# Attention and two MLPs on one core: two buffers for the last keys' values, local values in two transfers

### What is the reference?

```python
q_d, k_d, v_d = (t.reshape(B, H, S // 4, 4, D).mean(axis=3) for t in (q, k, v))
out_up = np.repeat(sm_attn(q_d, k_d, v_d), 4, axis=2)
mask = np.abs(pos[:, None] - pos[None, :]) < 4
out_local = softmax(np.where(mask, scale * q @ k.T, -1e9)) @ v
x = (out_up + out_local).transpose(0, 2, 1, 3).reshape(2304, 512)
h = x @ w_in;  x = (h - np.tanh(h)) @ w_out          # 512 -> 2048 -> 512
out = (sigmoid(x @ w_gate) * (x @ w_val)) @ w_out2   # 512 -> 1536 -> 512
```

### What was edited?

`v_few` gets a second buffer and a second semaphore; its loads go by unit, four before the third unit's q and k and two each at u = 1, 2, 3, 4, 7 and 8. Each unit's `v_win` comes by two transfers of four and five blocks. GpSimd sums group 1 at t = 5 (before: t = 2), group 2 at t = 6 and 9 (before: 5 and 6), group 3 at t = 12 and 13 (before: 9 and 13).

```diff
-        v_few = low.tile("v_few", [P, FACTOR, P])
+        v_few = [room.tile(f"v_few{i}", [P, FACTOR, P]) for i, room in enumerate((low, early))]
...
-        s_vfew = sem("v_few_loaded")
+        s_vfew = [sem(f"v_few_loaded{i}") for i in range(2)]
...
             def load_v(u):
                 wait(sp, s_val, u - 1)
-                sp.dma_start(v_win[u % 2][:, :, :], v_windows[u // PAIRS, u % PAIRS]).then_inc(s_v[u % 2], 16)
-            def load_v_few(k):
-                wait(sp, s_few, 2 * k)
-                for u in range(4 * k, 4 * k + 4):
-                    sp.dma_start(v_few[rows_of(u, 1), :, :].rearrange("p f n -> p (f n)"),
-                                 v_flat[u * P * S + MOST * FACTOR * P:(u + 1) * P * S].rearrange("(p x) -> p x", p=FEW)).then_inc(s_vfew, 16)
+                for part in (slice(0, NW // 2), slice(NW // 2, NW)):
+                    sp.dma_start(v_win[u % 2][:, part, :], v_windows[u // PAIRS, u % PAIRS][:, part, :]).then_inc(s_v[u % 2], 16)
+            def load_v_few(u):
+                if u >= 8:
+                    sp.wait_ge(s_few, 2 * (u // 4 - 1))
+                sp.dma_start(v_few[u // 4 % 2][rows_of(u, 1), :, :].rearrange("p f n -> p (f n)"),
+                             v_flat[u * P * S + MOST * FACTOR * P:(u + 1) * P * S].rearrange("(p x) -> p x", p=FEW)).then_inc(s_vfew[u // 4 % 2], 16)
+            FEW_LOADS = (1, 2, 3, 4, 7, 8)
...
             load_qk(0)
             load_qk(1)
+            for u in range(4):
+                load_v_few(u)
             load_qk(2)
             for u in range(UNITS):
...
-                if u in (0, 1, 3, 7):
-                    load_v_few((0, 1, 3, 7).index(u))
+                if u in FEW_LOADS:
+                    load_v_few(4 + 2 * FEW_LOADS.index(u))
+                    load_v_few(5 + 2 * FEW_LOADS.index(u))
...
-                if t < 3:
-                    few_sums(t - 1)
+                if t == 1:
+                    few_sums(0)
...
                 if t == 5:
-                    few_pairs(2)
+                    few_sums(1)
...
-                if t == 6:
-                    few_fours(2)
...
+                if t == 6:
+                    few_pairs(2)
                 if t == 9:
-                    few_pairs(3)
+                    few_fours(2)
...
+                if t == 12:
+                    few_pairs(3)
...
             def local_values(u):
-                pe.wait_ge(s_v[u % 2], 16 * (u // 2 + 1))
+                pe.wait_ge(s_v[u % 2], 32 * (u // 2 + 1))
```

More of the change, by code:

```diff
@@ L606, in few_pairs @@
             def few_pairs(k):
-                pool.wait_ge(s_vfew, 64 * (k + 1))
-                pool.tensor_tensor(v_few[:, 0:2, :], v_few[:, 0:2, :], v_few[:, 2:4, :], ALU.add).then_inc(s_few, 1)
+                pool.wait_ge(s_vfew[k % 2], 64 * (k // 2 + 1))
+                few = v_few[k % 2]
+                pool.tensor_tensor(few[:, 0:2, :], few[:, 0:2, :], few[:, 2:4, :], ALU.add).then_inc(s_few, 1)
             def few_fours(k):
@@ L613, in few_fours @@
                 pool.wait_ge(s_few, 2 * k + 1)
-                pool.tensor_tensor(v_few_down[k % 2][:, :], v_few[:, 0, :], v_few[:, 1, :], ALU.add).then_inc(s_few, 1)
+                pool.tensor_tensor(v_few_down[k % 2][:, :], v_few[k % 2][:, 0, :], v_few[k % 2][:, 1, :], ALU.add).then_inc(s_few, 1)
             def scale_rows(view, inv, n, width):
```

### What did one profiled run look like?

How to read it: one execution, slowest core, us unless ns; L and a number is a source line. 1 busy time by engine, 2 the same in 40 slices (tenths; PEclk the granted TensorE clock), 3 DMA queues, 4 the chain that set the end, 5 groups by cost and what they waited for, 6 DMA issues and landing times.

```text
span 900.5 us, 15692 instructions
## 1 busy us (share of the span) xinstructions
PE 887.1 (99%) x6088; PEld 834.2 (93%) x6088; DVE 579.2 (64%) x918; ACT 381.4 (42%) x720; POOL 282.0 (31%) x247
## 2 busy tenths in 40 slices
PE   7999999999999999999999999999999999999998
PEld 4877899999999999999999999999999999999997
DVE  7879977568765668566579556576444466444445
ACT  4667964445332334333264544443222243322221
POOL 4779877592030001030136558513100001000000
PEclk9989999999999999999999999999999999999999
DMA  8976587759563545545224877788755555665511
GB/s 229 246 209 191 194 310 278 256 189 406 206 221 146 204 182 186 200 176 210 89 76 175 315 281 281 280 313 341 279 212 210 211 210 210 251 240 210 210 47 70
DMA packets 36169, 197.01 MB, mean 219 GB/s; under 512 B 3744, under 2 KB 5280, under 8 KB 23040
## 3 DMA queue, kind: packets, MB, share of 16 engines
q1 hardware_dynamic: 29872, 162.69, 49.5%
q0 software_dynamic: 4032, 29.36, 8.7%
q10 hardware_dynamic: 2192, 3.97, 1.6%
HBM read 139.90 MB, written 56.10 MB: 218 GB/s over the span
## 4 chain that ended last, share of the span: by engine, by line
PE 96%; DVE 2%; issue 1%; DMA 0%; ACT 0%; POOL 0%; ACTq 0%; DVEq 0%
PE banks L888 48%; PE banks L960 21%; PE banks L1076 17%; PE banks L861 2%; PE banks L833 2%; PE banks L818 1%; PE banks L807 1%; PE banks L879 1%; PE banks L851 1%; PE banks L801 1%; DMA qk<-in_k_dram 0%; PE banks L846 0%; DVE x_all L1542 0%; DVE x_op L1453 0%; PE banks L866 0%
## 5 line engine op out<-in xcount | busy, mean ns | idle before, releaser
L888 PE MATMUL banks<-x_op,pair 128*128 128x384 f32 x1512 | 276.1, 335 | 0.0
L888 PEld LDWEIGHTS banks<-x_op,pair 128*128 128x128 f32 x1512 | 265.1, 188 | 7.2
L960 PE MATMUL banks<-g_parts,mid 128*128 128x384 f32 x1152 | 226.2, 335 | 1.4 <-DVE x_all L1542 1.3
L960 PEld LDWEIGHTS banks<-g_parts,mid 128*128 128x128 f32 x1152 | 201.7, 188 | 3.2 <-DVE x_all L1542 3.1
L888 PE MATMUL banks<-x_op,win 128*128 128x384 f32 x1008 | 201.2, 335 | 0.0
L888 PEld LDWEIGHTS banks<-x_op,win 128*128 128x128 f32 x1008 | 176.8, 188 | 0.4 <-issue 0.4
L1076 PE MATMUL banks<-wout,p_parts 128*128 128x512 f32 x648 | 162.9, 393 | 0.0
L1542 DVE TENSOR_TENSOR x_all<-banks,x_all 128x384 f32<-128x384 f32 x168 | 92.7, 555 | 83.8 <-PE banks L960 83.3
L1076 PEld LDWEIGHTS banks<-wout,p_parts 128*128 128x128 f32 x648 | 120.4, 188 | 20.7
L1660 DVE TENSOR_TENSOR x_all<-banks,x_all 128x512 f32<-128x512 f32 x90 | 62.1, 690 | 112.0 <-PE banks L1076 112.0
L676 POOL DMA_DIRECT2D wout<-kept_out x12 | 6.5, 538 | 211.4 <-PE banks L1076 211.4
(11 more groups left out here) (103 smaller groups left out, 991.9 us busy)
## 6 DMA issues: line engine op xcount, KB each, us to landing
pair<-kept_pair SPq DMA_DIRECT2D x24, 1792.0 KB, 10.3
win<-kept_in SPq DMA_DIRECT2D x16, 1792.0 KB, 7.3
kept_pair<-pair SPq DMA_DIRECT2D x12, 1792.0 KB, 11.8
mid<-kept_mid POOLq DMA_DIRECT2D x16, 1024.0 KB, 5.1
kept_in<-win SPq DMA_DIRECT2D x8, 1792.0 KB, 6.9
wout<-kept_out POOLq DMA_DIRECT2D x12, 1024.0 KB, 11.7
kept_mid<-mid SPq DMA_DIRECT2D x8, 1024.0 KB, 4.9
kept_out<-wout SPq DMA_DIRECT2D x6, 1024.0 KB, 15.8
```

Of the source, the lines that this page charges most:

```text
L888: mm = pe.matmul(bk[:, 0:T], weights[:, w, p - 1, kk, :], x_op[:, p - 1, x, kk, :], start=(first and kk == 0 and a == 0), stop=(last and k ...
L960: mm = pe.matmul(bk[:, 0:T], w[:, wp, f, m * P:(m + 1) * P], g[:, gp, 2 * f + t, :], start=(f == 0 and a == 0), stop=(f == 1 and a == 2))
```

### How long did it take before?

| | |
|---|---|
| median of 3 executions | 897.27 us (897.2, 897.27, 901.22) |
| the profiled execution's own time | 902.25 us |
| its span | 900.5 us |
| TensorE matmuls busy | 887.1 us, 99% of the span |
| VectorE, ScalarE, GpSimd busy | 579.2, 381.4, 282.0 us |
| chain that ended last | TensorE 96%, VectorE 2%, issue 1%, DMA 0% |

### Did it help?

The edit saved 0.5% of the run time.

| | before | after |
|---|---|---|
| median of 20 executions | 899.24 us (896.71 to 903.78) | 895.26 us (894.5 to 896.79) |
| ratio after / before | | 0.995, 95% interval 0.9938 to 0.9961 |
| profiled execution's own time, span | 902.25 us, 900.5 us | 895.53 us, 893.7 us |

The median fell by 4.0 us (899.24 - 895.26), 0.4%; the ratio, 0.995, stands for 0.5%. The times lie closer together: 2.3 us from the lowest to the highest where they were 7.1 us apart. The lowest time fell by 2.2 us (896.71 to 894.5), and of 20 executions nine took over 900 us before and none does now. The three executions shown ahead had their median at 897.27 us; over 20 it is 899.24.

What follows compares the result with a forecast made beforehand. TensorE was taken to bound the attention, the first 112 us, so the direct gain was about 0 us. From 897.3 us, losing the first stop's 3.4 us gave 893.9; the likeliest time was 896.8 us, range 893.2 to 901.4.

Steps and rivals of the forecast that it cites:

- within 0.5%: Whole kernel: the forecast's case of a time within 0.5% of before, chance 0.84; faster by more 0.09, slower by more 0.07.
- GpSimd's 3.7 us of waits are off the path: Attention, two waits near 15 and 22 us: nearly all go, but slack of 0.56 us makes the direct gain about 0.
- TensorE loses its time in stops that no engine causes and in half clock behind them: Attention: stop of 1.61 us at 20.32, a loss of 3.4 us; stop of 1.62 us at 47.95, 5.0 us with slow clock.
- Fewer bunched transfers may move or remove the first stop: Attention, stop at 20.32 us: removal gives 897.3 - 3.4 = 893.9 us, chance about a fourth; else 896.8 us.
- The quicker executions lack the second stop: Attention, stop at 47.95 us costing 5.0 us: taken to be in longer executions like the profiled 902.25 us, not quicker ones.
- More transfers would bring the second stop into most executions: Attention: 256 KB more before the third q and k and twice the local values' transfers give 901.2 us, the strongest slower case.

### Why was the prediction right, and where it was short?

The change gives the last keys' values a second buffer, spreads their loads, and brings each unit's local values by two transfers. The time fell within the forecast range of 893.2 to 901.4 us, 1.5 us under the likeliest 896.8, and at the edge of "within 0.5%": the ratio is 0.995. Part of that is luck: the base was about 2 us too low and the gain 3.5 us too small, and the two partly cancel.

**The main cause.** TensorE's code came late, in pieces of 16 KB, and TensorE stood for it. In the profiled execution of before it stopped for 1.62 us at 47.95 us and then ran 6.8 us at half clock, together 5.0 us; an earlier stop, at 20.32 us, had 3.4 us of half clock behind it. What makes the code late is the order in which SyncE asks for data. Before, SyncE stood from 11.6 to 18.2 us, because group 1 of the last keys' values shared a buffer with group 0, which GpSimd had not summed; the first weights and unit 5's q and k stood behind it and were then asked for in a rush. The DMA share was 0.99 and 1.02 in 30 to 50 us (0.91 and 0.94 with the change), and the piece that TensorE waited for began 5.1 us after TensorE had passed the boundary before it (2.0 us with the change). The second buffer and the new order are enough for the gain: with them alone, local values left in one transfer, the kernel took 895.48 us, ratio 0.9946, where before took 900.56. Putting a standstill of SyncE back into the changed kernel is enough to lose it: 897.74 us, ratio 1.0 (0.9985 to 1.0015), on another chip, where before took 898.03. But the standstill is not the whole of it: three kernels without it, with group 0 asked for where it was, had ratios of 0.9974, 1.0006 and 0.9992. What is shown is that the order as a whole decides, and that the standstill is one way to spoil it.

**GpSimd's 3.7 us of waits are off the path: right.** They went away, and TensorE took unit 1's probabilities at 19.99 us instead of 20.02. With SyncE's standstill put back they were away too, and the kernel had no gain.

**TensorE loses its time in stops that no engine causes and in half clock behind them: right, and it decided.** In the profiles of this study 15 stops of 1 us or more without a named engine lie between 17 and 65 us. Each ended 1.25 to 1.64 us after a 16 KB piece on the instruction queue had landed, and each lies on one grid of 123 or 124 matmuls, with just as many pieces landed as boundaries reached. In another execution, with two buffers and group 0 loaded where it was, the stop behind the same matmul as before was 3.0 us long. That the pieces are TensorE's code is inferred from this and from their number, 48 for 12,176 rows. That traffic delays them is supported by adding transfers: with 315 KB more for each unit two stops appeared and the time was 897.46 us, where the new order without them took 895.48 on the same chip. It isn't a matter of the DMA share alone: a second profile of the changed kernel had 0.98 and 1.01 in 30 to 50 us and no stop there.

**"Fewer bunched transfers may move or remove the first stop", 3.4 us with a chance of about a fourth, else nearly no gain: the step that was mis-sized.** The forecast put the likeliest gain at 0.5 us, without a term for it; the median fell by 4.0. It named the first stop, at 20.32 us. That one stayed, 1.41 us for 1.61, and only the half clock behind it went: the clock in 20 to 30 us was 1.00 for 0.83, and units 0 and 1 came 1.8 us closer. The second stop went too, and with it 5.0 us in the profiled execution. The forecast knew the second stop and what it cost, but took it for something of the longer executions that the change would not take away. It also read the load of SyncE by the number of its issues and not by where it stood; the row of SyncE that starts at 18.17 us, 6.5 us behind the end of the one before, was not used.

**The quicker executions lack the second stop: it fits, and they were not the rule.** The forecast started at 897.3 us, the median of three executions of 897.2, 897.27 and 901.22 us. Over 20 it is 899.24, with nine over 900 us. In 67 further executions of the kernel before, in two groups of runs on the first chip, the 35 with a mean granted clock of 0.996 or less had medians of 901.6 and 901.5 us and the other 32 of 897.5 in both; a stretch of 6.8 us at half clock takes 0.004 off that mean (3.4 of 900 us). On the other chip it was ten of 35, which fits its lower median. So the 4.0 us have two parts: about 2 us that every execution gains (the lowest time fell by 2.2, the closer units 0 and 1 are 1.8), and some 4 us more that the longer ones, about half, gain. Only one execution of before was profiled, so that the longer ones have the second stop is inferred from their clock. All 20 with the change lie under 896.8 us; in a later group one of twelve took 901.71.

**More transfers would bring the second stop into most executions, 901.2 us: didn't happen.** Two transfers for each unit's local values, put into the old kernel alone, gave 898.73 us, ratio 0.998 (0.9956 to 1.0005), two of twelve over 900 us. They neither gave the gain nor cost anything that shows. Even there the rush had a second way to cost: the first weights came late to GpSimd, whose program sums them ahead of its next step, so it scaled the next unit's probabilities late and TensorE stood 2.4 us.

**What stays open.** The shares of the parts aren't measured. With two buffers and one transfer of local values, putting one part of the order back left no gain clear of noise: group 0 in its old place 0.9992 (0.9964 to 1.0021), four transfers at a time 0.9988 (0.997 to 1.0007). In the old kernel, group 0 in front alone gave 0.9987 (0.9965 to 1.0009). One buffer with the other groups asked for later gave 0.9974 with four transfers at a time and 1.0006 with two, which no theory here foresaw; the second was measured on another chip, where the kernel before was itself 2.5 us quicker (898.03 us for 900.56), and the change wasn't run there. So the comparison of the changed kernel with and without the standstill runs over two chips. Why a stop of 1.61 us is followed by half clock and one of 1.41 us isn't, wasn't separated from where in time they fall.

### What carries over to other kernels?

When one queue issues transfers in program order, ask of every wait in it what stands behind: a buffer that seems free to share can hold back loads for which there was time, and they then come in a rush. A stop of the bounding engine for which no engine is named, always at the same instruction, may be its code coming late: count the instructions ahead of each such stop, see whether the counts lie on one grid, and look at when the pieces of the instruction queue start and land. A long wait in such a queue is worth testing by putting it back alone, and also by taking it away alone: here putting it back lost the gain, but taking it away in other ways did not bring all of it. Take the base from as many executions as the size of the effect needs; with times that spread over 7 us, three are too few for an effect of 4; and if they fall into two kinds, a profile shows one kind only.

### What did the hardware show that was not expected?

- A piece of 16 KB took 0.9 to 1.9 us to move, and TensorE went on 1.25 to 1.64 us after it had landed, in 15 cases of 15.
- A stop of 1.62 us cost 5.0 us in all, since the granted clock was at half (1.2 of 2.4 GHz) for 6.8 us behind it (50.4 to 57.3 us).
- The stops lay at fixed places, 123 or 124 matmuls apart; the same boundary was crossed with no stop, or with one of up to 3.0 us, by how late its piece began (2.0 us after the boundary before: no stop; 5.1: 1.62 us; 6.3: 3.0 us).
- Asking for 5 MB more in even portions still left a gain on the old order (0.9972); a wait of SyncE of 5 us in the order of the same transfers left none (1.0, on the other chip).
